# First expert's weights landed in their own places, routing tables computed in three parts, items 0 and 1 ended ahead of item 2

**Profile.** One profiled execution on the slowest core, in us unless ns is written; L12 is line 12 of the kernel. 1 busy time (PEld: TensorE's weight loads), 2 busy tenths in 40 slices (PEclk: granted clock), 3 DMA queues, 4 the chain that ended last, 5 costly groups with the idle time before them and its releaser, 6 DMA issues.

```text
span 1086.6 us, 16499 instructions
## 1 busy us (share of the span) xinstructions
PE 1000.0 (92%) x5904; PEld 817.4 (75%) x5905; DVE 471.7 (43%) x846; ACT 257.1 (24%) x405; POOL 174.0 (16%) x120
## 2 busy tenths in 40 slices
PE   4788783899999999998899999999999999999995
PEld 3677662688888888886678888888888888888884
DVE  6455554532222232222565454454554545445442
ACT  2233231112222112222122222222222222222220
POOL 2021022650008191000730010010000001001001
PEclk9888967899999999999899999999999999999999
DMA  9999954541113342120300010110100001001001
GB/s 215 230 264 295 278 205 150 182 165 48 39 39 116 126 139 103 39 77 19 126 1 16 24 39 1 40 39 1 40 10 29 5 33 39 0 0 39 1 1 39
DMA packets 29773, 88.26 MB, mean 81 GB/s; under 512 B 4512, under 2 KB 4512, under 8 KB 29728
## 3 DMA queue, kind: packets, MB, share of 16 engines
q1 hardware_dynamic: 15888, 47.18, 16.1%
q0 software_dynamic: 8736, 31.49, 8.4%
q10 hardware_dynamic: 5104, 8.98, 2.3%
HBM read 66.08 MB, written 21.54 MB: 81 GB/s over the span
## 4 chain that ended last, share of the span: by engine, by line
PE 81%; DMA 9%; DVE 3%; issue 2%; SPq 2%; ACT 1%; POOL 1%; ACTq 0%; DVEq 0%; POOLq 0%
PE duo L740 8%; PE duo L739 8%; PE duo L741 8%; DMA W_plain<-in_qk 8%; PE solo L643 4%; PE solo L645 4%; PE solo L644 4%; PE duo L629 4%; PE duo L627 4%; PE duo L628 4%; PE solo L747 4%; PE duo L749 4%; PE duo L747 4%; PE duo L748 4%; PE solo L749 4%; PE solo L748 4%
## 5 line engine op out<-in xcount | busy, mean ns | idle before, releaser
L739 PE MATMUL duo<-mem_r,W 128*128 128x512 f32 x384 | 154.3, 402 | 6.3 <-DVE mem L1237 6.3
L740 PE MATMUL duo<-mem_r,W 128*128 128x512 f32 x384 | 152.4, 397 | 0.0
L741 PE MATMUL duo<-mem_r,W 128*128 128x512 f32 x384 | 151.5, 394 | 0.0
L911 ACT ACTIVATE mem<-mem 128x512 f32<-128x512 f32 x96 | 60.7, 632 | 293.8 <-DVE mem L1232 293.8
L1232 DVE TENSOR_SCALAR mem<-duo 128x512 f32<-128x512 f32 x96 | 66.3, 691 | 132.2 <-PE duo L741 131.6
L496 POOL DMA_INDIRECT out<-staging,mem x24 | 23.4, 975 | 503.6 <-DVE staging L1223 498.9
L643 PE MATMUL solo<-W,mem_r 128*128 (+1 forms) x208 | 86.2, 415 | 18.8 <-DVE mem_r L1081 18.2
L1239 DVE TENSOR_TENSOR mem_r<-mem,mem_r 128x512 fp32r<-128x512 f32 x96 | 69.0, 719 | 66.9 <-ACT mem_r L913 66.9
L627 PE MATMUL duo<-W,mem_r 128*128 (+1 forms) x208 | 86.6, 416 | 5.2 <-DVE mem_r L1075 3.3
L913 ACT ACTIVATE mem_r<-mem 128x512 fp32r<-128x512 f32 x96 | 60.6, 632 | 127.9 <-DVE mem L1237 127.9
L739 PEld LDWEIGHTS duo<-mem_r,W 128*128 128x128 f32 x384 | 72.7, 189 | 24.1 <-issue 7.9
(11 more groups left out here) (180 smaller groups left out, 1578.8 us busy)
## 6 DMA issues: line engine op xcount, KB each, us to landing
W_plain<-in_qk SPq DMA_DIRECT2D x48, 384.0 KB, 9.5
W_plain<-in_v SPq DMA_DIRECT2D x48, 260.0 KB, 8.0
staging<-in_moe_w POOLq DMA_DIRECT2D x10, 1024.0 KB, 6.8
mem<-xs SPq DMA_DIRECT2D x27, 257.0 KB, 2.7
ys<-mem ACTq DMA_DIRECT2D x26, 256.5 KB, 3.7
mem<-ys SPq DMA_DIRECT2D x6, 1026.0 KB, 5.3
staging<-in_moe_w_in POOLq DMA_DIRECT2D x4, 1024.0 KB, 6.5
staging<-in_moe_w_out POOLq DMA_DIRECT2D x4, 1024.0 KB, 6.2
```

The costliest lines, as they stand in the source:

```text
L739: nc.tensor.matmul(psA[f % 2], w_in_at(0, kk, f), gxh[j][:, kk, :], start=(kk == 0), stop=False)
L740: nc.tensor.matmul(psA[f % 2], w_in_at(0, kk, f), gxl[j][:, kk, :], start=False, stop=False)
L741: done = nc.tensor.matmul(psA[f % 2], w_in_at(1, kk, f), gxh[j][:, kk, :], start=False, stop=(kk == KD - 1))
```

**Old kernel.**

- time, median of 3 runs: 1091.11 us (1089.97 to 1092.53)
- profiled execution: its own time, its span: 1088.66 us, 1086.6 us
- TensorE (PE) matmul busy: 1000.0 us, 92% of the span
- VectorE (DVE), ScalarE (ACT), GpSimd (POOL) busy: 471.7, 257.1, 174.0 us
- mean granted TensorE clock: 0.961
- chain that ended last: PE 81%, DMA 9%, DVE 3%, issue 2%, SP queue 2%

**Reference program.**

```python
# 1. chunked local attention: 8 heads of 64; chunks of 32 queries see 16 left + 32 + 8 right keys and 8 memory keys
a = softmax(scale * q_c @ k_ctx.T); x = a @ v_ctx                # then rows of 512
# 2. top-1 mixture of experts: E=8, D=512, F=1024
logits = x @ w_gate + modality_bias[modality_id]
e_idx = argmax(logits); gate_w = softmax(logits)[e_idx]
for e in range(E):
    out[mask_e] = gate_w[mask_e, None] * (maximum(x[mask_e] @ w1[e], 0) @ w2[e])
# 3. dense layer pair, hidden 2048
h = x @ w_in
g = where(h > 0, h, exp(minimum(h, 0)) - 1);  out = g @ w_out
```

**Change tried.** Each of the first expert's four pieces is loaded at once to the place in `W` where its low half will be (`first_raw`). ScalarE reads it there, and VectorE subtracts in place. SyncE issues the two pieces of `w1` and GpSimd the two of `w2`, both as soon as the first expert is known. On VectorE the low half of piece 2 moves ahead of the last batch's ranks and places. The tables are cut into three parts: up to the number of items, then `low_h(0)`, the tables of rows, ranks and ends, then `low_h(1)`, and last the destinations. On TensorE, item 1's hidden transposes and second layer come ahead of the transposes of item 2's rows, and item 2 has its first layer only; ScalarE and VectorE follow that order.

```diff
@@ -265,7 +265,7 @@
         y_stored, tags_ready, id_ready, y_ready = sem("y_stored"), sem("tags_ready"), sem("id_ready"), sem("y_ready")
-        first_staged = [sem(f"first_staged{j}") for j in range(2)]
+        first_staged = [sem(f"first_staged{n}") for n in range(2 * PIECES)]
         staged = [sem(f"staged{j}") for j in range(2)]
@@ -306,6 +306,11 @@
+        def first_raw(n):
+
+            at = PIECE * (n % PIECES)
+            return raw[n // PIECES][:, at:at + PIECE]
+
         def items_of(engine):
@@ -335,6 +340,9 @@
             sp.wait_ge(first_known, 2)
+            e = sp.value_load(first_expert[0:1, 0:1], min_val=0, max_val=E - 1)
+            for n in range(PIECES):
+                sp.dma_start(*w1_piece(w1, first_raw(n), e, n)).then_inc(first_staged[n], 16)
             for n in range(X_BUFS):
@@ -360,9 +368,9 @@
             sp.wait_ge(rows_known, 1)
-            items = items_of(sp)
             step(2, 0)
             step(3, 1)
+            items = items_of(sp)
             with sp.Fori(2, N_ITEMS // 2 + 1) as m:
@@ -423,11 +432,9 @@
             e = pool.value_load(first_expert[0:1, 0:1], min_val=0, max_val=E - 1)
-            pool.wait_ge(split_done, 1)
-            stage(e, 2)
+            for n in range(PIECES):
+                pool.dma_start(*w2_piece(w2, first_raw(PIECES + n), e, n)).then_inc(first_staged[PIECES + n], 16)
             scatter(BATCH - 1)
-            pool.wait_ge(split_done, 2)
-            stage(e, 3)
@@ -437,6 +444,7 @@
                     pool.wait_ge(summed, N_TILES)
+                    pool.wait_ge(split_done, 2 * PIECES)
                 for n in range(2 * PIECES):
@@ -687,12 +694,20 @@
             layer2(0, 0, 0)
+            turn_h(1, 1)
+            layer2(1, 1, 0)
             turn_rows(2, 0, 1)
 
 
             pe.wait_ge(item_ranks_known, 1)
             items = items_of(pe)
-            item(2, 0, 1, before_rank=0)
+            rank = rank_of(2)
+            pe.wait_ge(split_done, 2 * PIECES * rank + PIECES)
+            pe.wait_ge(xh_ready, 3)
+            pe.wait_ge(xl_ready, 3)
+            layer1(0, offset_of(rank), 0)
+            layer1(0, offset_of(rank), 1)
+            turn_rows(3, 1, 1)
             with pe.Fori(1, N_ITEMS // 2 + 1) as m:
@@ -808,12 +823,9 @@
-                if n < 2:
-                    act.wait_ge(first_staged[n], 16)
-                else:
-                    act.wait_ge(staged[n % 2], 16)
+                act.wait_ge(first_staged[n], 16)
                 at = first_w_at(n)
-                nc.scalar.activation(W[:, at:at + PIECE], staging[n % 2][:, :], ACT.Copy).then_inc(split_high, 1)
+                nc.scalar.activation(W[:, at:at + PIECE], first_raw(n), ACT.Copy).then_inc(split_high, 1)
@@ -849,11 +861,6 @@
                     exponents(s + 1)
-                if s == FIRST_AT + 1:
-                    act.wait_ge(first_known, 2)
-                    first = act.value_load(first_expert[0:1, 0:1], min_val=0, max_val=E - 1)
-                    for n in range(2):
-                        act.dma_start(*w1_piece(w1, staging, first, n)).then_inc(first_staged[n], 16)
             copy_xT(N_TILES - 1)
@@ -869,6 +876,7 @@
             relu(1, 1, 1)
+            high_h(1)
             high_x(2, 0)
@@ -882,7 +890,10 @@
             store(0)
-            item(2, 0)
+            relu(2, 0, 0)
+            relu(2, 0, 1)
+            high_x(3, 1)
+            store(1)
             with act.Fori(1, N_ITEMS // 2 + 1) as m:
@@ -1062,12 +1073,9 @@
                 at = first_w_at(n)
-                if n < 2:
-                    dve.wait_ge(first_staged[n], 16)
-                else:
-                    dve.wait_ge(staged[n % 2], 16)
+                dve.wait_ge(first_staged[n], 16)
                 dve.wait_ge(split_high, n + 1)
-                nc.vector.tensor_tensor(W[:, at + HALF:at + HALF + PIECE], staging[n % 2][:, :],
+                nc.vector.tensor_tensor(W[:, at + HALF:at + HALF + PIECE], first_raw(n),
                                         W[:, at:at + PIECE].bitcast(F32), ALU.subtract).then_inc(split_done, 1)
@@ -1098,9 +1106,9 @@
             tag(BATCH - 1)
+            low_w(2)
             take_ranks(BATCH - 1)
             place(BATCH - 1)
-            low_w(2)
             low_x(1, 1)
@@ -1117,6 +1125,9 @@
             nc.vector.tensor_scalar(live[:, 0:1], end_rest[:, E - 1:E], tiles_first, None, ALU.add).then_inc(live_known, 1)
+
+            low_h(0)
+
             c.link(nc.vector.tensor_tensor(end_e, end_rest, not_first, ALU.mult))
@@ -1150,8 +1161,6 @@
-            low_h(0)
-
             c.link(nc.vector.tensor_tensor(at_rank, over_ranks(rank_e), rank_id, ALU.is_equal))
@@ -1163,6 +1172,8 @@
+
+            low_h(1)
@@ -1186,7 +1197,8 @@
             low_x(2, 0)
-            item(2, 0)
+            low_x(3, 1)
+            take_y(1, 1)
             with dve.Fori(1, N_ITEMS // 2 + 1) as m:
@@ -1261,10 +1273,11 @@
         with ExitStack() as plain:
-            W_plain, mem = (plain.enter_context(nc.sbuf_tensor(name, [P, n], F32)) for name, n in (("W_plain", 4 * PART), ("mem", MEM_COLS)))
+            parts = [plain.enter_context(nc.sbuf_tensor(f"W_plain{n}", [P, cols], F32)) for n, cols in enumerate((RANK, HALF, HALF, HALF, HALF))]
+            mem = plain.enter_context(nc.sbuf_tensor("mem", [P, MEM_COLS], F32))
         W, mem_r = (ctx.enter_context(nc.sbuf_tensor(name, [P, n], F32R)) for name, n in (("W", 4 * PART), ("mem_r", MEM_COLS)))
         staging = [ctx.enter_context(nc.sbuf_tensor(f"staging{j}", [P, PIECE], F32)) for j in range(2)]
-        program(nc, args, out, dram, mem, mem_r, W_plain, W, staging)
+        program(nc, args, out, dram, mem, mem_r, parts[0], (parts[2], parts[4]), W, staging)
```

More of the change, by code:

```diff
@@ L106, in take, with w1_piece, w2_piece @@
         return flat
-def w1_piece(w1, staging, e, n):
+def w1_piece(w1, to, e, n):
     per = KD // PIECES
-    return (staging[n % 2][:, :].rearrange("p (k f) -> p k f", k=per),
+    return (to.rearrange("p (k f) -> p k f", k=per),
             w1[bass.ds(e, 1), P * per * n:P * per * (n + 1), :].rearrange("o (k p) f -> p (o k) f", p=P))
-def w2_piece(w2, staging, e, n):
+def w2_piece(w2, to, e, n):
     per = KF // PIECES
-    return (staging[n % 2][:, :].rearrange("p (k f) -> p k f", k=per),
+    return (to.rearrange("p (k f) -> p k f", k=per),
             w2[bass.ds(e, 1), P * per * n:P * per * (n + 1), :].rearrange("o (k p) f -> p (o k) f", p=P))
@@ L132, in w_out_piece, with program @@
             w_out[PER * P * n:PER * P * (n + 1), :].rearrange("(k p) f -> p k f", p=P))
-def program(nc, args, out, dram, mem, mem_r, W_plain, W, staging):
+def program(nc, args, out, dram, mem, mem_r, W_plain, raw, W, staging):
     qk, v, modality, w_gate, modality_bias, w1, w2, w_in, w_out = args
@@ L415, in stage @@
             def stage(e, n):
-                piece = w1_piece(w1, staging, e, n) if n < PIECES else w2_piece(w2, staging, e, n - PIECES)
+                to = staging[n % 2][:, :]
+                piece = w1_piece(w1, to, e, n) if n < PIECES else w2_piece(w2, to, e, n - PIECES)
                 pool.dma_start(*piece).then_inc(staged[n % 2], 16)
@@ L446, in split @@
                     high, low = W[:, at:at + PIECE], W[:, at + HALF:at + HALF + PIECE]
-                    pool.wait_ge(staged[n % 2], 16 * (PIECES * r + n // 2))
+                    pool.wait_ge(staged[n % 2], 16 * (PIECES * (r - 1) + n // 2 + 1))
                     nc.gpsimd.tensor_scalar(high, staging[n % 2][:, :], 1.0, 0.0, ALU.mult, ALU.add).then_inc(split_high, 1)
@@ L458, in _ @@
             pool.wait_ge(ends_known, 1)
-            pool.wait_ge(split_done, 2 * PIECES)
             for r in range(1, E):
```

**After the run.** New time over old: 0.9951, so close to no change.

| | before | changed |
|---|---|---|
| median, 11 runs each | 1090.48 us (1086.6 to 1094.29) | 1085.39 us (1081.61 to 1090.39) |
| ratio to before | | 0.9951, 95% interval 0.993 to 0.9972 |
| profiled execution: time, span | 1088.66, 1086.6 us | 1082.2, 1080.2 us |

Faster by about 5 us, where 15.5 us were forecast. Lines that were not needed above: when the first expert is known in the kernel before (VectorE's timeline) and when item 0's rows are transposed (TensorE's timeline).

What follows compares the result with a forecast made beforehand. TensorE was taken as starved at the handover from attention to the experts, waiting 18.18 us. Gains of 12, 5.7 and 0.9 us, less about 2 and 1 to 2, were summed as 15.5 us: 1075.5 us, between 1070 and 1083.

Steps and rivals of the forecast that it cites:

- The wait at item 0's second layer: Handover to experts: tables start near 170, 12 us earlier; second layer near 174 instead of 191.66; 18 us gap nearly closes.
- Item 1's second layer ahead of item 2's rows: TensorE before item 2's rows land: this layer fills the time ahead of the landing, so item 3's first layer gains 5.7 us.
- the transposes: Item 1's transposes on TensorE, also ahead of item 2's rows: about 0.9 us gained for item 3's first layer.
- the uncovered split: Before item 3's first layer: nothing covers the split of item 3's rows any more, a loss of about 2 us.
- I take 1 to 2 us: Cost allowed for 2 MB more coming in beside the scatters and the load of item 0's rows: 1 to 2 us.
- DMA engines 0.86 busy: Counter-argument: between 140 and 150 us the DMA engines were already 0.86 busy at 299 GB/s, before 2 MB more.
- the padding writes taken as unchanged: Item 2's load follows the padding writes, these the first table part; rows landed at 201.4 before, should land near 189.

Runs made afterwards that it cites:

- a second profile: The changed kernel itself, unaltered, run and profiled once more beside the kernel with both undone: 1086.14 us, ratio 0.9944 of before.

**Why the prediction was right in direction and wrong in size.**

**Main cause.** The change removes an 18.18 us wait of TensorE ahead of item 0's second layer, and moves item 1's second layer ahead of item 2's rows. Of the 15.5 us forecast, about 5 arrived (1085.39 against 1090.48 us), because transfers now get in each other's way on the DMA engines in three places: w1 with the third batch's scatters, w2 with the load of item 0's rows, and the last scatters with the padding writes. With the last two undone (w2 held until item 0's rows have landed, and the last ranks taken ahead of the low half of the third piece) the kernel took 1076.48 us beside 1086.14 us for the changed one and 1091.76 us before: 15.3 us between the medians (ratio 0.985), the size of the forecast. That it comes so near the forecast is partly luck, since the first meeting is still there: the rows' load was issued 2.7 us later than before (11.58 against 8.90 us after the first expert is known). Only because the load itself then took 1.1 us less than before do the rows come 1.6 us late, about what the forecast had allowed.

**The wait at item 0's second layer: right.** Forecast was that the tables start 12 us earlier once the last piece of weights no longer arrives at 178 us. From item 0's rows to the tables it took 31.24 us before and 18.86 after, 12.4 us less. The second layer then waits for nothing. Because the rows came later, the tables started at 176.84 us and not at the forecast 170, 6.6 us earlier than before when counted from the moment the first expert is known.

**Item 1's second layer ahead of item 2's rows: right, a little less.** A net 4.6 us were forecast for the stretch from item 2's load to item 3 (5.7 for the layer, 0.9 for the transposes, less 2 for the uncovered split). It shrank from 22.40 to 18.52 us, 3.9, and in a second profile to 19.46, 2.9. With w2 held and the last ranks taken first it was 17.00 us, 5.4 less.

**Failed: "I take 1 to 2 us" for item 0's rows.** They came 5.8 us later than before, counted from when the first expert is known (18.73 against 12.94 us; in a second profile 17.45). Two things make it up. SyncE can issue the load only when the third batch's scatters have landed. From the last scatter's issue to that load it took 6.5 us before, 10.1 in the changed kernel and 5.15 with w1 issued by ScalarE at its old step, so it is the early w1 that holds the scatters; with w2 held and w1 as in the changed kernel it stayed at 10.1. Then the load itself took 5.85 us (6.36 in the second profile) instead of 4.04, beside w2; with w2 held it took 2.83 and 2.97. How much of this the change added is less sure than that w2 costs 3 us: with the old loading of weights and the new order the load took 6.24 us. The step had a number for this, DMA engines 0.86 busy, and priced it at a fraction. The share alone did not tell the two kernels apart, for it was about 1 beside that load before as well (407 GB/s from 146 to 150 us). What the forecast left out is the bytes still queued: with 2 MB more asked for, the engines stayed 0.99 and 0.85 busy from 150 to 158 us, where they had fallen to 0.21, and the transfer that came late was the one TensorE waits for.

The Trainium skill says in "DMA: Bandwidth & Descriptors", section "Issuing engines are not separate DMA queues", that DMAs started by different engines run on the same 16 DMA engines and interleave. The run agrees: holding a load issued by GpSimd made one issued by SyncE 3.0 us shorter (5.85 to 2.83 us). Issuing w1 from ScalarE instead of SyncE, with w2 still early, fits too: the same load then took 8.55 us, and item 3 started no earlier (71.66 against 71.25 us).

**Failed: the padding writes taken as unchanged.** The forecast let item 2's rows follow the tables at the old distance. From the tables to item 2's load it took 15.14 and 16.05 us instead of 13.21. The low half of the third piece now stands ahead of the last ranks, and the last scatters with them came to lie on the padding writes. SyncE took 9.32 us to issue the eight writes (8.02 before), and the last one landed after 4.32 us (3.04 before). Item 2's rows then took 6.57 us to land (5.73 before). With the ranks taken first again the distance from the tables to item 2's load was 13.67 us and, with w2 held as well, 13.20. Together these two failed steps are 5.8 and 1.9 us in the first profile. The terms of the forecast (12, 5.7, 0.9, -2 and -1.5) add up to 15.1 us, which it wrote as 15.5. Of the 15.1, 4.3 us more went to item 0's rows than the 1.5 allowed, 1.9 to the padding writes and 0.7 to item 1's layer, and the tables gave 0.4 more: 8.6 us, and the trace shows 8.5 up to item 3 (79.79 to 71.25 us).

**What stays open.** In the traces the changed kernel gains 8.5 us up to item 3, and the medians 5.1 us. From item 3 to the end it took 869.7 and 869.4 us against 868.6 before, which gives back about 1 us. The rest may be attention, which differs by more than that between executions; that is not shown. With w2 held and the last ranks taken first the trace gains 16.2 us up to item 3 and then takes 872.2 us to the end, 3.6 us more than before, and why is not known. The share of the new order alone is also open: with the old loading of weights it gained 1.9 us up to item 3 in its trace, and 0.6% in time (1086.68 against 1093.02 us), which is no less than the whole change gained (0.5%). That w1's place in SyncE's queue, and not only its start 2 us earlier, holds the scatters was not tried.

**What to carry to other kernels.**

Before a load is moved earlier, list what is in flight at its new time and which of it the critical engine waits for next. Here that transfer paid for the early load's bytes, and the busy share of the DMA engines (0.86 from 140 to 150 us) did not give the price; the bytes still to come did. Ask for each piece as late as its first reader allows: w2 issued 12 us later left the tables where they were (18.66 against 18.86 us behind item 0's rows) and made the rows' load 3 us shorter. When an operation is moved ahead of another on a side engine, follow what the delayed one releases: here 2.3 us of VectorE work, with the wait for its input, put the last scatters 4 us later behind item 0's rows (15.1 against 11.2 us) and onto the padding writes.

**What the runs showed of the hardware.**

- Attention's length varies between executions of the same instructions. The first expert was known between 138.25 and 145.85 us in the eight traces, and the granted TensorE clock of the stretch from 100 to 130 us was 0.94 in the kernel before and 0.73 in the one with the new order alone, whose attention is the same code. In those 30 us the second got through fewer matmuls. The changed kernel shows it too, within one program: 0.94 in one profile, 0.72 in the other, with the first expert known 6.6 us later. The windows of before and of the new order alone:

```profile
100.00:130.00 30.00, 23.59 (x446) 20.65 (x436) 15.63 (x42) 10.01 (x19) 5.76 (x6) 0.94 1.02 294
```

```profile
100.00:130.00 30.00, 23.59 (x364) 20.84 (x356) 12.77 (x32) 7.49 (x13) 5.75 (x6) 0.73 1.00 265
```

- SyncE's read of a padding row's address took longer while the DMA engines were busy. Eight reads come one before each padding write; they had a median of 273 ns before, 424 and 532 ns in the two profiles of the changed kernel, and 275 ns with w2 held and the last ranks taken first. That the DMA traffic is the cause is likely and was not tried by itself. The DMA engines were 0.39 busy from 182 to 188 us before and 1.02 in the changed kernel. The reads before and changed (shortest, median, longest in ns; first and last start):

```profile
L357 SPq TENSOR_LOAD <-mem x8: 268/273/278, 182.8 to 190.5; - x8
```

```profile
L365 SPq TENSOR_LOAD <-mem x8: 264/424/684, 177.2 to 186.2; - x8
```

- A short wait cost more than its length. In the changed kernel TensorE waited 1.85 us for item 2's rows and 1.69 us for their split; the clock granted from 200 to 203 us was 0.62, that is mostly the lower level of 1.2 GHz, and from item 2's first layer to the next transposes it took 7.1 us (201.00 to 208.09). With w2 held and the last ranks taken first only the second wait was left, the clock granted from 194 to 200 us was 1.00 (2.4 GHz) and the same work took 5.7 us (195.35 to 201.03). Over all the kernels with the new order: in the four traces in which TensorE waited 1.79 to 2.53 us for item 2's rows, this work took 6.9 to 8.3 us; in the three in which it did not wait for them, 5.7 us. The changed kernel's windows, then those with w2 held and the ranks first:

```profile
200.00:203.00 3.00, 2.00 (x5) 1.62 (x6) 1.79 (x2) 0.00 (x0) 2.69 (x3) 0.62 0.22 88
203.00:206.00 3.00, 3.00 (x12) 2.37 (x11) 0.00 (x0) 0.50 (x1) 2.92 (x2) 0.81 0.79 98
```

```profile
194.00:197.00 3.00, 1.65 (x7) 1.43 (x8) 2.67 (x2) 0.30 (x1) 2.92 (x2) 1.00 0.41 161
197.00:200.00 3.00, 3.00 (x14) 2.43 (x14) 1.98 (x1) 0.60 (x1) 2.70 (x2) 1.00 0.03 5
```
